# Every matmul of a convolution and two MLPs on 64-row halves of the array, in pairs

### What is the reference?

```python
w = exp(weight - weight.max(-1)); w = w / (w.sum(-1) + 1e-9)      # 8 heads x 7 taps
x = einsum('hk,bskhg->bshg', w, windows(x_pad))                   # 4 x 4096 x 192
h = x @ w_in;  r = maximum(h, 0);  x = (r * r) @ w_out            # MLP A
h = x @ w_in2; g = maximum(0.01 * h, h); return g @ w_out2        # MLP B
```

### What does the change do?

Each matmul is replaced by two on 64 rows each, which write two different banks. In the up projection the 192 channels are three units of 64. The two matmuls are of two chunks, with unit 0 on the low rows and unit 1 on the high rows for the first product, the reverse for another, and unit 2 on both: nine pairs for two chunks. The swapped order of the units needs a copy of the input across partitions, made by DMA (`copy_across`); the weights come from the host in this order. In the down projection the two matmuls are the two 64-row halves of a chunk, five pairs for a chunk; their sums stand in two banks and are added when they leave PSUM. The rest of the output, high and low weight product, stands in rows that must also be added across partitions (`turn_rest`, `add_rest`). So A and B share one set of sum banks. The engines now step by pairs of chunks.

```diff
+UNIT = P // 2
+UNITS = 3
 TILE = 512
-LAG = 3
-RING = LAG + 1
+HALF = TILE // 2
...
+            def copy_across(m, tile, last=False):
+                t = inp[buffer(m, tile, last)]
+                sp.wait_ge(in_hi_ready[m], tile + 1)
+                sp.wait_ge(in_lo_ready[m], tile + 1)
+                for to, of in ((LOW, HIGH), (HIGH, LOW)):
+                    sp.dma_start(t[to, :, 1, :].bitcast(F32), t[of, :, 0, :].bitcast(F32)).then_inc(copied[m], 16)
...
+            def both(banks, left, right, start=False, stop=False):
+                nc.tensor.matmul(banks[0][:, :], left[0], right[0], start=start, stop=stop)
+                return nc.tensor.matmul(banks[1][:, :], left[1], right[1], start=start, stop=stop)
+            def halves(t):
+                return t[LOW], t[HIGH]
+            def product(m, p, tile, last, unit, w, v, start=False, stop=False):
+                c = 2 * p % RING
+                return both(h_ps[c:c + 2], halves((win_hi, win_lo)[w][m][:, p, unit, :]),
+                            halves(inp[buffer(m, tile, last)][:, v, unit, :]), start, stop)
+            def up(m, p, n, tile, first=False, last=False):
+                if first and p % QP == 0:
+                    pe.wait_ge(win_lo_ready, p // QP + 1)
+                if p == 0:
+                    pe.wait_ge(in_hi_ready[m], tile + 1)
+                    pe.wait_ge(in_lo_ready[m], tile + 1)
+                    pe.wait_ge(in_rest_hi_ready[m], REST_STEPS[m] * tile + REST_STEPS[m])
+                    pe.wait_ge(in_rest_lo_ready[m], REST_STEPS[m] * tile + REST_STEPS[m])
+                    pe.wait_ge(copied[m], 32 * tile + 32)
+                pe.wait_ge(h_emptied, n - 2)
+                for k, unit in enumerate((0, 2, 1)):
+                    product(m, p, tile, last, unit, HI, HI, start=k == 0)
+                    product(m, p, tile, last, unit, LO, HI)
+                    done = product(m, p, tile, last, unit, HI, LO, stop=k == 2)
+                done.then_inc(h_ready, 2)
...
-            def down(m, c, n, tile, first=False, last=False):
-                w_hi, w_rest, w_lo = (wout[m][:, c, k * P:(k + 1) * P] for k in range(3))
-                hi, lo = g_hi[:, c % RING, :], g_lo[:, c % RING, :]
-                main, rest = sums(m, tile, last)
-                begin, end = c == 0, c == CHUNKS - 1
-                if first and c % QC == 0:
-                    pe.wait_ge(wout_lo_ready, 2 * (c // QC) + 2)
-                if c == 0 and emptied(m, tile, last):
-                    pe.wait_ge(*emptied(m, tile, last))
-                pe.wait_ge(g_hi_ready, n + 1)
-                nc.tensor.matmul(main, w_lo, hi, start=begin, stop=False)
-                nc.tensor.matmul(rest, w_rest, hi, start=begin, stop=False)
-                pe.wait_ge(g_lo_ready, n + 1)
-                nc.tensor.matmul(rest, w_rest, lo, start=False, stop=end)
-                nc.tensor.matmul(main, w_hi, lo, start=False, stop=False)
-                nc.tensor.matmul(main, w_hi, hi, start=False, stop=end).then_inc(down_done, 1)
...
+            def down(m, p, n, e, first=False):
+                for c in (2 * p, 2 * p + 1):
+                    w_hi, w_rest, w_lo = (halves(wout[m][:, c, k * P:(k + 1) * P]) for k in range(3))
+                    hi, lo = halves(g_hi[:, c % RING, :]), halves(g_lo[:, c % RING, :])
+                    begin, end = c == 0, c == CHUNKS - 1
+                    if first and c % QC == 0:
+                        pe.wait_ge(wout_lo_ready, 2 * (c // QC) + 2)
+                    pe.wait_ge(g_hi_ready, n + c - 2 * p + 1)
+                    if begin and not (isinstance(e, int) and e == 0):
+                        pe.wait_ge(rest_emptied, e)
+                    both(rest_ps, w_rest, hi, start=begin)
+                    pe.wait_ge(g_lo_ready, n + c - 2 * p + 1)
+                    done = both(rest_ps, w_rest, lo, stop=end)
+                    if end:
+                        done.then_inc(rest_done, 1)
+                    if begin and not (isinstance(e, int) and e == 0):
+                        pe.wait_ge(sums_emptied, e)
+                    both(y_ps, w_lo, hi, start=begin)
+                    both(y_ps, w_hi, lo)
+                    both(y_ps, w_hi, hi, stop=end).then_inc(down_done, 1)
+            def phase(m, n0, e, tile, then=None, first=False, last=False):
+                for p in range(PAIRS):
+                    ahead = p + RING // 2
+                    if ahead < PAIRS:
+                        up(m, ahead, n0 + 2 * ahead, tile, first, last)
                     elif then:
-                        then(ahead - CHUNKS, n0 + ahead)
-                    down(m, c, n0 + c, tile, first, last)
-            warm_up()
+                        then(ahead - PAIRS, n0 + 2 * ahead)
+                    down(m, p, n0 + 2 * p, e, first)
+            pe.wait_ge(warm_zeros, 1)
+            for _ in range(WARM_UP):
+                both(y_ps, halves(zeros[:, 0:P]), halves(zeros[:, :]), start=True, stop=True)
             up_first()
...
+            def leave_psum(e, n_end):
+                starting = isinstance(e, int) and e == 0
+                sc.wait_ge(rest_done, e + 1)
+                if not starting:
+                    sc.wait_ge(rest_emptied, e)
+                nc.scalar.copy(rest_low[:, :], rest_ps[0][:, :]).then_inc(rest_low_ready, 1)
                 sc.wait_ge(down_done, n_end)
-                if m == B:
-                    sc.wait_ge(y_ready[B], 2 * tile + 2)
-                elif not starting:
-                    sc.wait_ge(y_ready[A], 2 * tile)
-                nc.scalar.copy(y_rest_lo[m][:, :], rest[REST:P, :]).then_inc(y_rest_lo_ready[m], 1)
-                if m == B:
-                    sc.wait_ge(out_stored, 32 * tile + 32)
-                elif not starting:
-                    sc.wait_ge(*split_of(B, tile - 1))
-                nc.scalar.copy(y[m][:, :], main).then_inc(y_ready[m], 1)
-            def phase(m, n0, side):
-                for c in range(CHUNKS):
-                    activate(m, c, n0 + c)
-                    if c:
-                        round_hi(c - 1, n0 + c - 1)
-                    elif not first_phase(n0, 0):
-                        round_hi(CHUNKS - 1, n0 - 1)
-                    for work in side.get(c, ()):
+                if not starting:
+                    sc.wait_ge(sums_emptied, e)
+                nc.scalar.copy(sum_low[:, :], y_ps[0][:, :]).then_inc(sum_low_ready, 1)
+            def turn_rest(e):
+                sc.wait_ge(rest_emptied, e + 1)
+                if not (isinstance(e, int) and e == 0):
+                    sc.wait_ge(y_rest_ready, e)
+                nc.scalar.copy(rest_swapped[LOW, :], rest_both[HIGH, :]).then_inc(rest_turned, 1)
+                nc.scalar.copy(rest_swapped[HIGH, :], rest_both[LOW, :]).then_inc(rest_turned, 1)
+            def phase(m, n0, between, side):
+                for p in range(PAIRS):
+                    for c in (2 * p, 2 * p + 1):
+                        activate(m, c, n0 + c)
+                    for work in between.get(p, ()):
+                        work()
+                    for c in (2 * p, 2 * p + 1):
+                        round_hi(c, n0 + c)
+                    for work in side.get(p, ()):
                         work()
...
+            def leave_psum(m, e, tile):
+                starting = isinstance(e, int) and e == 0
+                ve.wait_ge(rest_low_ready, e + 1)
+                if not starting:
+                    ve.wait_ge(y_rest_ready, e)
+                nc.vector.tensor_tensor(rest_both[:, :], rest_ps[1][:, :], rest_low[:, :],
+                                        ALU.add).then_inc(rest_emptied, 1)
+                ve.wait_ge(sum_low_ready, e + 1)
                 if m == B:
                     ve.wait_ge(out_stored, 32 * tile + 32)
+                elif not starting:
+                    ve.wait_ge(in_lo_ready[B], tile)
+                nc.vector.tensor_tensor(y[m][:, :], y_ps[1][:, :], sum_low[:, :], ALU.add).then_inc(sums_emptied, 1)
+            def add_rest(m, e, tile):
+                ve.wait_ge(rest_turned, 2 * e + 2)
+                if m == A and not (isinstance(e, int) and e == 0):
+                    ve.wait_ge(in_rest_lo_ready[B], tile)
+                nc.vector.tensor_tensor(y_rest[m][:, :], rest_both[:, :], rest_swapped[:, :],
+                                        ALU.add).then_inc(y_rest_ready, 1)
...
+                side = convolve(t + 2, [0, 0, 1, 2, 2, 2, 3, 3, 3, 4, 4, 4, 5, 5], TAP_ORDER)
+                side[2].append(lambda: add_rest(A, 2 * t + 1, t + 1))
+                side[5].append(lambda: split_lo(A, t + 2))
+                phase(B, n0, {1: [lambda: leave_psum(A, 2 * t + 1, t + 1)]}, side)
+                phase(A, n0 + CHUNKS, {1: [lambda: leave_psum(B, 2 * t + 2, t)]},
+                      {2: [lambda: add_rest(B, 2 * t + 2, t)],
+                       4: [lambda: split_lo(B, t + 1)]})
```

More of the change, by code:

```diff
@@ L31 @@
 P = 128
+UNIT = P // 2
+UNITS = 3
 TILE = 512
```

(238 more changed lines are left out.)

229 lines of the change are left out of this document (75 added, 154 removed).

### What does the profiler show before the change?

How to read it: one execution, slowest core, us unless ns; L and a number is a source line. 1 busy time by engine, 2 the same in 40 slices (tenths; PEclk the granted TensorE clock), 3 DMA queues, 4 the chain that set the end, 5 groups by cost and what they waited for, 6 DMA issues and landing times.

```text
span 2343.7 us, 33358 instructions
## 1 busy us (share of the span) xinstructions
PE 2334.6 (100%) x10279; PEld 1928.3 (82%) x10279; DVE 1687.4 (72%) x2761; ACT 1308.4 (56%) x2363; POOL 1.2 (0%) x6
## 2 busy tenths in 40 slices
PE   9999999999999999999999999999999999999999
PEld 7888888888888888888888888888888888888887
DVE  8866777767776677776777766777667776677765
ACT  6655555555555555555555555555555555555554
POOL 0000000000000000000000000000000000000000
PEclk9999999999999999999999999999999999999999
DMA  3100000000000000000000000000000000000000
GB/s 109 39 14 14 14 0 14 14 14 14 9 5 14 14 14 14 0 14 14 14 14 0 14 14 14 14 0 14 14 14 14 0 14 14 14 14 8 5 7 14
DMA packets 23200, 32.92 MB, mean 14 GB/s; under 512 B 2704, under 2 KB 10896, under 8 KB 23184
## 3 DMA queue, kind: packets, MB, share of 16 engines
q1 hardware_dynamic: 23040, 32.71, 4.7%
q10 hardware_dynamic: 144, 0.01, 0.0%
HBM read 20.13 MB, written 12.58 MB: 14 GB/s over the span
## 4 chain that ended last, share of the span: by engine, by line
PE 99%; DVE 1%; DMA 0%; issue 0%; ACT 0%; SPq 0%; ACTq 0%
PE y_rest_ps L296 10%; PE y_ps L298 10%; PE y_ps L297 10%; PE y_rest_ps L294 10%; PE y_ps L293 10%; PE h_ps L228 10%; PE h_ps L231 10%; PE h_ps L229 10%; PE h_ps L232 10%; PE h_ps L230 10%; DVE conv L483 0%; DMA stage_rest<-w_in_a 0%; DVE conv_rest L483 0%; DMA tap_raw<-taps 0%; DVE g L542 0%
## 5 line engine op out<-in xcount | busy, mean ns | idle before, releaser
L349 ACT ACTIVATE act<-h_ps 128x512 f32<-128x512 f32 x1024 | 612.4, 598 | 1004.6 <-PE h_ps L232 999.6
L549 DVE TENSOR_TENSOR g_lo<-g,g_hi 128x512 fp32r<-128x512 f32 x1024 | 701.7, 685 | 0.1
L542 DVE TENSOR_TENSOR g<-act 128x512 f32<-128x512 f32 x512 | 354.7, 693 | 415.7 <-ACT act L349 414.7
L357 ACT ACTIVATE g_hi<-g 128x512 fp32r<-128x512 f32 x1024 | 640.1, 625 | 9.0 <-DVE g L542 8.0
L544 DVE SCALAR_TENSOR_TENSOR g<-act 128x512 f32<-128x512 f32 x512 | 354.7, 693 | 227.5 <-ACT act L349 226.5
L296 PE MATMUL y_rest_ps<-g_lo,wout 128*128 128x512 f32 x1024 | 398.9, 390 | 0.9 <-DVE g_lo L549 0.8
L293 PE MATMUL y_ps<-g_hi,wout 128*128 128x512 f32 x1024 | 398.4, 389 | 1.1 <-ACT g_hi L357 1.1
L297 PE MATMUL y_ps<-g_lo,wout 128*128 128x512 f32 x1024 | 398.4, 389 | 0.0
L294 PE MATMUL y_rest_ps<-g_hi,wout 128*128 128x512 f32 x1024 | 398.4, 389 | 0.0
L298 PE MATMUL y_ps<-g_hi,wout 128*128 128x512 f32 x1024 | 398.4, 389 | 0.0
L228 PE MATMUL h_ps<-in_hi,win_lo 128*128 128x512 f32 x1020 | 396.9, 389 | 0.2 <-issue 0.2
(11 more groups left out here) (63 smaller groups left out, 1207.6 us busy)
## 6 DMA issues: line engine op xcount, KB each, us to landing
x_raw<-x_tiles SPq DMA_DIRECT2D x32, 259.0 KB, 2.7
out_tiles<-y SPq DMA_DIRECT2D x32, 256.0 KB, 2.1
x_raw_rest<-x_rest SPq DMA_DIRECT2D x32, 131.0 KB, 2.5
out_tiles<-y_rest SPq DMA_DIRECT2D x32, 128.0 KB, 2.3
stage_out<-w_out_a SPq DMA_DIRECT2D x4, 384.0 KB, 4.7
stage_out<-w_out_b SPq DMA_DIRECT2D x4, 384.0 KB, 3.4
stage_in<-w_in_a SPq DMA_DIRECT2D x4, 256.0 KB, 3.8
stage_rest<-w_in_a SPq DMA_DIRECT2D x8, 128.0 KB, 4.0
```

The source lines that it names most:

```text
L357: nc.scalar.activation(g_hi[:, c % RING, :], g[:, c % RING, :], ACT.Copy).then_inc(g_hi_ready, 1)
L549: nc.vector.tensor_tensor(g_lo[:, c % RING, :], g[:, c % RING, :], g_hi[:, c % RING, :].bitcast(F32), ALU.subtract).then_inc(g_lo_ready, 1)
```

### How fast was the old version?

| what | value |
|---|---|
| median of 3 runs | 2346.08 us (2345.94 to 2346.15) |
| profiled execution | 2345.46 us, span 2343.7 us, granted clock 1.00 |
| PE busy | 2334.6 us (100%), 10279 matmuls |
| PEld busy | 1928.3 us (82%), 10279 weight loads |
| DVE busy | 1687.4 us (72%) |
| ACT busy | 1308.4 us (56%) |
| chain that ended last | PE 99%, DVE 1% |
| g_lo<-g,g_hi on DVE (L549) | x1024, 685 ns |
| g<-act on DVE (L542, L544) | x1024, 693 ns |
| act<-h_ps and g_hi<-g on ACT | x1024 each, 598 and 625 ns |
| x_raw<-x_tiles, 259 KB | 2.7 us from issue to landing |

### What happened to the run time?

Change in run time: -4.6%.

The changed kernel takes 2238.0 us, median of four runs (2237.39 to 2238.82), against 2346.0 us (2345.36 to 2346.15). The ratio is 0.954, with a 95% interval of 0.9524 to 0.9557. That is 108 us less.

A forecast was written before the change was run, and what follows sets the result against it. TensorE was taken to bound the kernel: 2346 us less 116 us for fewer slots is 2230, start (3 us) and end (2 us) make 2235, and 10 us of waits make 2245 us, range 2222 to 2300.

The forecast's parts named there:

- A pair costs what one whole matmul cost: TensorE: two 64-row matmuls on different rows take one full matmul's time, 0.227 us, as read from warm-up pairs.
- The outcome feared: TensorE: pairs with real data do not overlap throughout, 19 half matmuls a chunk, about 4420 us; chance of slower 0.08.
- 9.5 slots a chunk in place of 10: TensorE: up projection takes nine slots for two chunks instead of ten, removing 116 us from the path that sets the end.
- the down projection keeps its five slots: TensorE, down projection: five slots a chunk after the change as before, with no gain or cost counted.
- The start, put at 3 us: Start-up: a copy across partitions must land before the second third of the first up projection, adding some 3 us.
- The end, put at 2 us: End of the kernel: two more copies of 0.59 us each and a longer add, adding some 2 us.
- 10 us for waits in the steady state: Steady state: allowance of 10 us for waits of a fraction of a microsecond a phase, as VectorE loses its slack.
- VectorE full in a phase of B: VectorE, B phase of 16 chunks: passes, convolution, adds and splits sum to 34.6 us, all of a 34.5 us phase.

### Why was the prediction right, and which of its terms were not?

The main cause of the 108 us is the number of slots of TensorE. A slot, one matmul of 128 rows or one pair of 64 rows, takes 0.2266 us in both kernels (8826 matmuls and 8825 pairs in the same 2000 us, both without a gap). The change brings the slots from 10240 to 9728, which is 512 x 0.2266 = 116 us. With a tenth pair added to the up projection of each two chunks (510 pairs), the kernel took 2352.15 us, 114.2 us more than the changed one: the slots alone gave the whole gain back.

- **A pair costs what one whole matmul cost.** Right. It was read from pairs of zeros in the warm-up, and it holds for real data through the run. It holds only because the halves stand on different rows: with both matmuls of each up pair on the low rows the kernel took 3280.55 us, so 4608 pairs cost 0.226 us more each. The outcome feared, near 4420 us, needed pairs of real data that do not overlap; the two halves start 0.03 us apart and the next pair 0.22 or 0.23 us later, so it did not come about.
- **9.5 slots a chunk in place of 10, 116 us on the critical path.** Right: TensorE is busy for all of the 2000 us looked at, so every slot taken out shortens the run.
- **What the prediction left out: why the down projection had to change.** It said that the down projection keeps its five slots, which is so, and saw no price or gain in it. With whole matmuls there and pairs only in the up projection the kernel took 2476.96 us, slower than before. Each change between whole matmuls and pairs adds about 0.23 us, 0.47 us a round trip, and that kernel has 512 round trips. The trace of the kernel before had such a price in it: in its warm-up two whole matmuls and a pair come round in 1.09 us (10.58 to 11.67 us), where three slots are 0.68 us.
- **The start, put at 3 us.** Mis-sized. At 100 us the changed kernel is 33 slots, 7.5 us, behind; TensorE is idle for 11.4 us of these 100 us, for 4.0 us before. Its longest waits are 2.4 us and 3.5 us, for the copies across partitions of the first two tiles of A; the second tile was not in the prediction. The pairs behind each wait run at a granted clock of 0.50, the level of 1.2 GHz, and come every 0.43 us, until 18.4 us and until 56.0 us. The first slow pair comes earlier, at 12.1 us, after 1.8 us without work before 10.6 us. Without the two copies and their waits the kernel took 2234.97 us, only 3.0 us less, since 4.2 us of waits for splits and rounding on VectorE and ScalarE took the place of 5.9 us. The slow pairs of the second stretch were gone, but from 12.29 to 15.02 us six pairs still came 0.42 to 0.59 us apart. It was still 23 slots, 5.2 us, behind at 100 us. These other 4 to 5 us belong to the start-up as a whole and were not taken apart further; the busy share of VectorE in the first 100 us, 87% after and 88% before, does not tell the kernels apart.
- **The end, put at 2 us.** Mis-sized: 5.8 us from the start of the last matmul to the end of the span, for 5.5 us before. The two added copies, which turn the rest across partitions, took 0.62 us each where 0.59 us was put, and they stand in the chain that ended last. The end grew by only 0.3 us, as the rest of the output now leaves first: before, its copy out of PSUM started 0.4 us behind the start of the last matmul (2338.62 for 2338.20 us), after, 0.2 us ahead of it (2229.43 for 2229.66 us).
- **10 us for waits in the steady state.** This step failed: there were none. The prediction had VectorE full in a phase of B, 34.6 us in 34.5 us. Measured, it is busy 30.5 us in one half of a tile's 69 us and 25.7 us in the other. The sum used 0.69 us for each pass, the time of one alone, but two passes back to back take 1.29 us, since the second starts before the first ends: 32 of them are 20.6 us for 22 us. The taps of the convolution overlap too: one on both parts of the channels takes 1.07 us from start to start (999.51 to 1000.58 us), where the sum had 0.747 + 0.479 = 1.23 us. TensorE waited neither for VectorE nor for the one set of sum banks in the 2000 us looked at. How much of that is the slack of VectorE and how much the two pairs of chunks that TensorE works ahead was not tested.

So 116 us of gain less 7.5 us at the start and 0.3 us at the end is 108 us, as measured. The prediction of 2245 us was 7 us high: it had 15 us of added cost, 3 + 2 + 10, and 8 us were measured, nearly all at the start.

The table by windows of the kernel after, one tile's two phases, and its timeline of VectorE with a tap on both parts, the start of the next, and two passes together (start us, us):

```profile
...
997.20:1031.70 34.50, 34.50 (x308) 32.58 (x306) 30.54 (x53) 22.71 (x41) 0.00 (x0) 1.00 0.08 23
1031.70:1066.20 34.50, 34.50 (x307) 32.56 (x306) 25.65 (x41) 22.07 (x38) 0.00 (x0) 1.00 0.12 31
...
```

```profile
...
999.51 0.74 DVE L522 SCALAR_TENSOR_TENSOR conv<-x_raw,tap_w,conv 128x512 f32<-128x512 f32 x1
1000.18 0.48 DVE L522 SCALAR_TENSOR_TENSOR conv_rest<-x_raw_rest,tap_w,conv_rest 128x256 f32<-128x256 f32 x1
1000.58 0.74 DVE L522 SCALAR_TENSOR_TENSOR conv<-x_raw,tap_w,conv 128x512 f32<-128x512 f32 x1
...
1001.84 1.29 DVE L561 SCALAR_TENSOR_TENSOR g<-act 128x512 f32<-128x512 f32 x2
...
```

The timeline of TensorE in the warm-up of the kernel before, two whole matmuls, a pair and the next two (start us, busy us of a row):

```profile
...
10.58 0.73 PE L262 MATMUL y_ps<-zeros 128*128 128x512 f32 x2
11.24 0.49 PE L265 MATMUL h_ps<-zeros 64*128 64x512 f32 x1
...
11.67 0.73 PE L262 MATMUL y_ps<-zeros 128*128 128x512 f32 x2
...
```

The timeline of TensorE of the kernel after at the second wait for a copy, whose pairs then come 0.43 us apart:

```profile
...
53.35 0.76 PE L228 MATMUL h_ps<-inp,win_hi 64*128 64x512 f32 x1 [3.52 <-DMA inp<-inp]
...
54.34 0.62 PE L228 MATMUL h_ps<-inp,win_hi 64*128 64x512 f32 x1
...
54.77 0.62 PE L228 MATMUL h_ps<-inp,win_hi 64*128 64x512 f32 x1
...
```

And its table by windows for the two stretches at the lower clock (0.50 in the column of the granted clock):

```profile
...
16.00:18.40 2.40, 2.40 (x12) 1.91 (x14) 1.93 (x5) 1.89 (x3) 0.00 (x0) 0.50 0.87 260
53.40:56.00 2.60, 2.60 (x12) 2.25 (x14) 2.50 (x5) 2.21 (x5) 0.00 (x0) 0.50 0.96 338
...
```

### What carries over to other kernels?

Where TensorE is busy without a gap, count slots: two 64-row matmuls on different halves of the rows and different banks took one slot here, so a contraction of 192 rows need not be padded to 256. Count the changes between whole and halved rows as well: each cost about 0.23 us, and 1024 of them turned a gain of 108 us into a loss of 131 us (2476.96 us). Price passes of an engine by their spacing, not by the time of one alone.

### What did the runs show of the hardware?

- With the down projection on whole matmuls and the up projection in 64-row pairs, each of the two steps around a change between them took 0.32 to 0.34 us in place of 0.23 us, 0.09 to 0.11 us more. The first weight load of the new kind was held back by 0.35 us, and the busy time of the first matmul after the change rose from 0.39 to 0.49 or 0.50 us. The profile shows no semaphore wait at these places.
- Matmuls on different halves of the rows need not start together, nor in the order of the program. With both matmuls of each up pair on the low rows, a high-row matmul of the next down projection started at 999.85 us. Three low-row matmuls that the program issues ahead of it started behind it: two of the up projection at 1000.07 and 1000.29 us, and its own partner at 1000.52 us. The high rows ran 0.67 us, three slots, ahead of the low ones.
